# A reordered attention and expert pipeline, with idle matmuls in its first part

## What was changed

- The lists are reordered. The keys of a chunk (two scans, a reciprocal and a product on VectorE), the range sums on ScalarE and the queries on GpSimd, which were tied to the A1 step of the chunk before, get steps of their own, D. In BACK, D and V2 and S2 now come first. The X steps stand closer together, and A2 of the last chunk of each half stands before its last K tiles. Q (the last split of the squares) stands apart from the V tile.
- `after` has two buffers and `qd` three; the keys wait for the state of two chunks before, not of one.
- In LAST, w_in is split in the W steps, high part on ScalarE, low part on VectorE (both were VectorE's); Y splits the first x of the second network, Z splits w_out. H1 moves behind V5.
- In the first batch, the low parts of w_k go from GpSimd to VectorE, and each weight has its own semaphore; the zeroing of raw0 and of the probs goes from VectorE to GpSimd; the loads of the first chunks are ordered ahead of those of the weights.
- In the first batch TensorE does idle matmuls of the identity with itself (128 x 128, float32) behind the steps in WARMING, into the last bank; they are 68, and nothing reads them.

```diff
-FRONT = [("R", 0), ("A1", 3), ("R", 1), ("R", 2), ("A2", 3), ("K", 0), ("K", 1), ("A1", 4),
-         ("K", 2), ("K", 3), ("A2", 4), ("K", 4), ("K", 5), ("A1", 5), ("K", 6), ("K", 7), ("A2", 5), ("V", 0),
-         ("X", 6), ("X", 7), ("V", 1), ("X", 8), ("X", 9), ("V", 2), ("X", 10), ("X", 11), ("S", 2)]
-BACK = [("R", 3), ("R", 4), ("R", 5), ("K", 8), ("A1", 0), ("K", 9), ("K", 10), ("A2", 0), ("K", 11), ("A1", 1),
-        ("K", 12), ("K", 13), ("A2", 1), ("K", 14), ("A1", 2), ("K", 15), ("V", 3), ("A2", 2), ("X", 0), ("V", 4),
-        ("X", 1), ("X", 2), ("X", 3), ("V", 5), ("X", 4), ("X", 5), ("S", 5)]
+FRONT = [("R", 0), ("A1", 3), ("R", 1), ("R", 2), ("D", 4), ("A2", 3), ("K", 0), ("K", 1), ("A1", 4), ("K", 2),
+         ("D", 5), ("A2", 4), ("K", 3), ("K", 4), ("A1", 5), ("K", 5), ("A2", 5), ("K", 6), ("K", 7), ("Q", 7),
+         ("X", 6), ("X", 7), ("X", 8), ("V", 0), ("X", 9), ("X", 10), ("X", 11), ("V", 1)]
+BACK = [("D", 0), ("V", 2), ("S", 2), ("R", 3), ("R", 4), ("R", 5), ("K", 8), ("K", 9), ("A1", 0), ("K", 10), ("D", 1),
+        ("A2", 0), ("K", 11), ("A1", 1), ("K", 12), ("D", 2), ("A2", 1), ("K", 13), ("A1", 2), ("K", 14), ("D", 3),
+        ("A2", 2), ("K", 15), ("Q", 15), ("X", 0), ("X", 1), ("X", 2), ("V", 3), ("X", 3), ("X", 4), ("X", 5),
+        ("V", 4), ("V", 5), ("S", 5)]
-START = [(kind, c) for c in range(NC // 2) for kind in ("A1", "A2")] + [("X", m) for m in range(6)]
+START = [("D", 0), ("D", 1), ("A1", 0), ("D", 2), ("A2", 0), ("A1", 1), ("D", 3), ("A2", 1), ("A1", 2), ("A2", 2)]
+START += [("X", m) for m in range(6)]
...
+LAST[LAST.index(("K", 11)):LAST.index(("K", 11))] = [("W", 0)]
+LAST[LAST.index(("K", 12)):LAST.index(("K", 12))] = [("W", 1)]
+LAST[LAST.index(("K", 13)):LAST.index(("K", 13))] = [("W", 2)]
+LAST[LAST.index(("V", 3)):LAST.index(("V", 3))] = [("Y", 0)]
+LAST += [("V", 4), ("Z", 0), ("H", 0), ("V", 5), ("S", 5), ("H", 1)]
...
+WARMING = {("D", 0): 30, ("A1", 0): 4, ("A1", 1): 4, ("A1", 2): 4, ("A2", 2): 26}
...
-                    hold(dve, state_done, b, NC - 1, c - 1 if c >= 1 else 0)
+                    hold(dve, state_done, b, NC - 1, max(c - 2, 0))
+                    hold(dve, knat_ps, b, NC - 1, c - 1 if c >= 2 else 0)
...
-                    hold(dve, y_done, b, NC, c - 1)
+                    hold(dve, y_done, b, NC, c - 2)
                     hold(dve, seeds_done, b, NC, c + 2)
-                    nc.vector.tensor_tensor_scan(row(qd[i]), before, row(seeds), 1.0,
+                    nc.vector.tensor_tensor_scan(row(qd[c % 3]), before, row(seeds), 1.0,
...
+                def warm(n):
+
+                    for _ in range(n):
+                        nc.tensor.matmul(ps_mm[NBANK - 1][:, 0:P], ident[:, :], ident[:, :], start=True, stop=True)
...
+                        if attends and isinstance(b, int):
+                            warm(WARMING.get((kind, n), 0))
```

More of the change, by code:

```diff
@@ L42 @@
 DVE_LOWS = tuple(range(NX))
-WEIGHT_STEPS = {("A2", 0): (0, 1, 2), ("A2", 1): (3, 4, 5), ("R", 0): (6, 7), ("R", 1): (8, 9), ("R", 2): (10, 11),
+WEIGHT_STEPS = {("A1", 1): (0, 1, 2), ("A1", 2): (3, 4, 5), ("R", 0): (6, 7), ("R", 1): (8, 9), ("R", 2): (10, 11),
                 ("K", 0): (12, 13)}
-WEIGHTS_FOR = {("R", 0): GD, ("K", 0): 2 * GD, ("V", 0): 2 * GD + GF, ("X", 6): 2 * GD + GF}
-SECOND_STEPS = {9: 0, 10: 1, 12: 2, 13: 3}
+WEIGHTS_FOR = {("R", 0): (0, GD), ("K", 0): (1, GD), ("V", 0): (2, GF), ("X", 6): (2, GF), ("Q", 0): (2, 2)}
 NH = B * GF
 NGS = 3
-LAST = [step for step in BACK if step[0] in "RKVS" and step not in (("V", 4), ("V", 5), ("S", 5))]
-LAST += [("H", 0), ("V", 4), ("H", 1), ("V", 5), ("S", 5)]
+LAST = [step for step in BACK if step[0] in "RKVSQ" and step not in (("V", 4), ("V", 5), ("S", 5))]
+LAST[LAST.index(("K", 11)):LAST.index(("K", 11))] = [("W", 0)]
[3 more added lines that the diff above has]
+LAST += [("V", 4), ("Z", 0), ("H", 0), ("V", 5), ("S", 5), ("H", 1)]
 HEAD = 2
@@ L97, in batch @@
     def batch(b, kind, n):
-        half = n // GF if kind == "K" else n // GD
-        return B if b is None else b if half else later(b)
+        half = n // GF if kind in "KQ" else n // GD
+        return B if b is None else b if half or (kind, n) in (("V", 2), ("S", 2)) else later(b)
     def row(t):
@@ L151, in network @@
                 vpad = [sb(f"vpad{i}", [P, NP, 2, PE2]) for i in range(2)]
-                after = sb("after", [ROWS, NP, GAP])
+                after = [sb(f"after{i}", [ROWS, NP, GAP]) for i in range(2)]
                 seeds = sb("seeds", [ROWS, NP, GAP])
                 starts = sb("starts", [ROWS, NP, GAP])
-                qd = [sb(f"qd{i}", [ROWS, NP, GAP]) for i in range(2)]
+                qd = [sb(f"qd{i}", [ROWS, NP, GAP]) for i in range(3)]
                 kd = [sb(f"kd{i}", [ROWS, NP, CH]) for i in range(2)]
@@ L251, in network @@
             w_hi_done = sem("w_hi_done")
-            w_lo_done = sem("w_lo_done")
+            w_lo_done = [sem(f"w_lo_done{i}") for i in range(3)]
             gaps = attention("gaps")
+            raw0_zeros = attention("raw0_zeros")
             excess_done = attention("excess_done")
@@ L266, in network @@
             probs_done = attention("probs_done")
+            probs_zeros = attention("probs_zeros")
             update_done = attention("update_done")
@@ L332, in load @@
                     hold(sp, vpad_done, b, NC, c - 2)
-                    for a in range(2):
+                    for a in (1, 0):
+                        if isinstance(b, int) and c < 3 and a == 0:
+                            sp.wait_ge(gaps, c + 1)
+                            sp.wait_ge(raw0_zeros, 1)
                         sp.dma_start(raw[i][64 * a:64 * a + D, :, :, 0:CH], qka[b, c, a]).then_inc(raw_in[i], 16)
@@ L350, in _ @@
                     for c in range(NC):
-                        if c < 3:
-                            sp.wait_ge(gaps, c + 1)
                         load(0, c)
-                        if c == 1:
+                        if c == 2:
                             sp.dma_start(mus[:, :, :], mu).then_inc(mu_in, 16)
                             weights(wr)
-                        if c == 2:
                             weights(wk)
+                        if c == 3:
                             weights(wv)
@@ L405, in _ @@
             def _(pool):
+                if attends:
+                    nc.gpsimd.memset(raw[0][32:64, 0:3:2, :, 0:CH], 0.0).then_inc(raw0_zeros, 1)
+                    pool.wait_ge(raw0_zeros, 1)
                 nc.gpsimd.memset(xT[:, :, 0:1], 0.0).then_inc(consts, 1)
@@ L415, in _ @@
                     for s in state:
-                        nc.gpsimd.memset(s[:, :, :], 0.0)
+                        last = nc.gpsimd.memset(s[:, :, :], 0.0)
+                    last.then_inc(consts, 1)
                     for t in vpad:
-                        last = nc.gpsimd.memset(t[:, :, :, :], 0.0)
-                    last.then_inc(consts, 1)
+                        nc.gpsimd.memset(t[:, :, :, :], 0.0)
+                    for t in probs:
+                        last = nc.gpsimd.memset(t[:, :, :], 0.0)
+                    last.then_inc(probs_zeros, 1)
                 for s in stored:
@@ L443, in run @@
                 def run(b, steps):
[L444 to L447, removed]
                     for kind, n in steps:
-                        if att and kind == "A1" and n + 1 < NC:
-                            queries(b, n + 1)
-                        if first:
+                        if attends and kind == "D":
+                            queries(b, n)
+                        if isinstance(b, int):
                             for m in WEIGHT_STEPS.get((kind, n), ()):
-                                w_low(m)
+                                if LAND[m][0] is not wk:
+                                    w_low(m)
                 run(0, START + FRONT)
@@ L501, in mix_high @@
                     if isinstance(b, int) and m == 6:
-                        act.wait_ge(w_lo_done, WEIGHTS_FOR["X", m])
+                        act.wait_ge(w_lo_done[WEIGHTS_FOR["X", m][0]], WEIGHTS_FOR["X", m][1])
                     nc.scalar.activation(xm[r][0][:, g, half * TW:(half + 1) * TW], mix[m % NMIX][:, :],
@@ L541, in x_high, with wi_high @@
                     nc.scalar.activation(xs[b % 2][0][:, g, :], x2[:, g, :], ACT.Copy).then_inc(xs_hi, 1)
+                def wi_high(g):
+                    if g == 0:
+                        act.wait_ge(wi_in, 16 * GD)
+                        act.wait_ge(tile_done, NT * B + PLACE["R", 5] + 1)
+                    nc.scalar.activation(wi[0][:, g, :], stage2[:, g * FF:(g + 1) * FF], ACT.Copy).then_inc(w2_hi, 1)
                 def wo_high(g):
@@ L592, in run @@
                     att = b is not None and attends
-                    if att and first:
-                        excess(b, 0)
                     for kind, n in steps:
@@ L599, in run @@
                         if att:
+                            if kind == "D":
```

(83 more changed lines are left out.)

12 lines of the change are left out of this document (6 added, 6 removed).

## The program it belongs to

```python
for t in range(S):                                   # attention
    state = alpha[:, :, t, :, None] * state + np.einsum('bhd,bhe->bhde', k[:, :, t], v[:, :, t])
    y[:, :, t] = np.einsum('bhd,bhde->bhe', q[:, :, t], state)
x = y as (batch, seq, 384)
x_prev = x shifted by one step                       # first network
xk = mu_k * x + (1.0 - mu_k) * x_prev
xr = mu_r * x + (1.0 - mu_r) * x_prev
x = 1.0 / (1.0 + np.exp(-(xr @ w_r))) * (np.maximum(xk @ w_k, 0.0) ** 2 @ w_v)
h = np.maximum(x @ w_in, 0.0)                        # second network
conv_out[:, t] = conv_w[0] * h[:, t-1] + conv_w[1] * h[:, t] + conv_w[2] * h[:, t+1]
out = h / (1.0 + np.exp(-conv_out)) @ w_out
```

## Where the time went without the edit

| what | value |
|---|---|
| median of 3 runs | 644.59 us |
| the profiled execution | 644.79 us |
| its span in the trace | 643.1 us |
| TensorE busy | 578.4 us, 90% |
| VectorE busy | 454.2 us, 71% |
| ScalarE busy | 360.8 us, 56% |
| GpSimd busy | 88.8 us, 14% |
| mean granted clock of TensorE | 0.962 |

### Its profile

How to read it: one execution, slowest core, us unless ns; L and a number is a source line. 1 busy time by engine, 2 the same in 40 slices (tenths; PEclk the granted TensorE clock), 3 DMA queues, 4 the chain that set the end, 5 groups by cost and what they waited for, 6 DMA issues and landing times.

```text
span 643.1 us, 10850 instructions
## 1 busy us (share of the span) xinstructions
PE 578.4 (90%) x3690; PEld 561.7 (87%) x3690; DVE 454.2 (71%) x663; ACT 360.8 (56%) x788; POOL 88.8 (14%) x105
## 2 busy tenths in 40 slices
PE   0756998979998979998979999699999999999994
PEld 1756988979998979998979999599999999999993
DVE  7767966976757977757977755756767767767662
ACT  1458664737664737655727654635556666656551
POOL 3451601320301320301310300000000000000000
PEclk9877999989999989999989999889999999999997
DMA  8972330523330523330521005500201202002002
GB/s 141 278 109 39 62 61 27 88 50 87 60 65 24 94 41 86 61 61 29 93 37 49 0 12 197 170 21 19 74 1 73 75 1 74 0 1 75 1 0 76
DMA packets 44438, 40.41 MB, mean 63 GB/s; under 512 B 2800, under 2 KB 42096, under 8 KB 44400
## 3 DMA queue, kind: packets, MB, share of 16 engines
q1 hardware_dynamic: 40944, 35.22, 24.8%
q10 hardware_dynamic: 3456, 4.72, 2.1%
HBM read 30.49 MB, written 9.44 MB: 62 GB/s over the span
## 4 chain that ended last, share of the span: by engine, by line
PE 37%; DVE 28%; ACT 14%; issue 10%; DMA 2%; SPq 1%; DVEq 0%; ACTq 0%
PE ps_mm L89 9%; PE ps_mm L91 8%; PE ps_mm L90 8%; DVE cv L800 5%; DVE gate L808 5%; DVE cv L803 4%; ACT cv L563 4%; DVE sqs L767 4%; ACT gate L569 4%; ACT h L555 2%; PE ps_y L940 2%; PE ps_y L941 2%; PE ps_y L942 2%; PE ps_scores L913 2%; DVE sq L762 2%
## 5 line engine op out<-in xcount | busy, mean ns | idle before, releaser
L485 ACT ACTIVATE xT<-ps_y 32x128 f32<-32x128 f32 (+2 forms) x216 | 58.1, 269 | 61.7 <-PE ps_y L942 55.6
L89 PE MATMUL ps_mm<-sqs,wv 128*128 128x384 f32 x192 | 67.8, 353 | 18.0 <-DVE sqs L767 17.4
L89 PE MATMUL ps_mm<-xm_k,wk 128*128 128x384 f32 x192 | 67.2, 350 | 0.0
L767 DVE TENSOR_TENSOR sqs<-sq,sqs 128x384 fp32r<-128x384 f32 x64 | 52.5, 823 | 20.3 <-ACT sqs L511 19.9
L91 PE MATMUL ps_mm<-sqs,wv 128*128 128x384 f32 x192 | 65.7, 342 | 0.0
L90 PE MATMUL ps_mm<-sqs,wv 128*128 128x384 f32 x192 | 65.4, 341 | 0.0
L91 PE MATMUL ps_mm<-xm_k,wk 128*128 128x384 f32 x192 | 64.5, 336 | 0.0
L90 PE MATMUL ps_mm<-xm_k,wk 128*128 128x384 f32 x192 | 64.4, 336 | 0.0
L434 POOL TENSOR_TENSOR qd<-raw,qd 112x512 f32<-112x512 f32 x24 | 28.7, 1197 | 255.4 <-DVE qd L714 255.4
L569 ACT ACTIVATE gate<-cv 128x768 f32<-128x768 f32 x32 | 27.1, 847 | 61.6 <-DVE cv L803 56.3
L89 PEld LDWEIGHTS ps_mm<-sqs,wv 128*128 128x128 f32 x192 | 36.5, 190 | 22.9 <-DVE sqs L767 22.8
(11 more groups left out here) (135 smaller groups left out, 1656.2 us busy)
## 6 DMA issues: line engine op xcount, KB each, us to landing
raw<-in_qka SPq DMA_DIRECT2D x48, 288.0 KB, 5.5
vraw<-in_v SPq DMA_DIRECT2D x24, 192.0 KB, 2.4
x_scratch<-rs ACTq DMA_DIRECT2D x24, 192.0 KB, 1.9
x<-x_scratch SPq DMA_DIRECT2D x12, 384.0 KB, 4.4
out_y<-ys SPq DMA_DIRECT2D x24, 192.0 KB, 2.1
sq_landing<-in_w_k SPq DMA_DIRECT2D x3, 512.0 KB, 9.4
stage<-in_w_in SPq DMA_DIRECT2D x3, 512.0 KB, 5.1
stage<-in_w_out SPq DMA_DIRECT2D x8, 192.0 KB, 3.2
```

Of the source, the lines that this page charges most:

```text
L89: nc.tensor.matmul(out_ap, w_hi, x_hi, start=first, stop=False)
L485: last = nc.scalar.activation(xT[q0:q0 + rows, g, 1 + c * CH:1 + (c + 1) * CH], ps_y[r0:r0 + rows, p * CH:(p + 1) * CH], ACT.Copy)
L767: nc.vector.tensor_tensor(sqs[1][:, n % GF, :], sq[n % 2][:, :], sqs[0][:, n % GF, :].bitcast(f32), ALU.subtract).then_inc(sq_lo, 1)
```

## Timing with the edit

Run time went down by 3.3%.

The changed kernel takes 623.03 us (median of 4 runs, 622.57 to 624.3), against 643.9 us of the kernel before in the same runs. The ratio is 0.9673, with a 95% interval of 0.964 to 0.9705: faster by about 21 us. The profiled execution has a span of 621.2 us (before 643.1) and a mean granted clock of 0.985 (before 0.962).

A forecast was written before the change was run, and what follows sets the result against it. The prediction took TensorE to bound most of the kernel, with VectorE setting the pace in part of each batch. It summed 11 + 7 + 4 - 1 = 21 us off 644.6, predicting 623 us, 8 times in 10 between 612 and 636.

The forecast's parts named there:

- the loop over the batches: In the 33 us stretch of each batch where VectorE sets the pace: about 11 us back over three batches.
- the end of the first network: Where the first network ends, moving the w_in and w_out splits off the path: 7 us of roughly 9 back.
- the start: Before the first R tile: earlier keys, zeroing on GpSimd and idle matmuls give perhaps 4 us, minus 1.
- what the forecast named first: At the first network's end: VectorE stands behind the 5.9 us load of w_in.
- a late load of w_out: At the first network's end: the 4.2 us load of w_out starts only once w_in is split.
- 3 to 4 us of the 5.5 back per batch: In the loop, of TensorE's 5.5 us idle per batch, 3 to 4 us come back: about 11 us in all.
- VectorE is busy for 30 of 33 us there: In the loop's 33 us stretch, VectorE is at 30, sets the pace, and the change takes no work off it.
- The 1 us set against the gain of the start: At the start: VectorE gets the w_k split, and 30 idle matmuls may outlast the first scores' readiness: minus 1 us.
- the idle matmuls fill the gap before the first R tile: At the start: idle matmuls should fill TensorE's 7.3 us gap at no cost, part of perhaps 4 us.

## Review

### Why the prediction was right, and where its terms were not

The forecast of 623 us and the measured 623.03 agree to the microsecond by luck: it is a sum in which the errors cancelled. The forecast had three terms: the loop over the batches at 11 us, the end of the first network at 7 and the start at 3 (4 less 1). The traces, between instructions that both kernels have, show 4.7, 9.8 and 7.4. The first and the last of these are good to some 2 us: a second profile of the old start and loop, that of the kernel before with the new end alone, had a start shorter by 2.3 us and a loop longer by 2.4.

- **The main cause is the end of the first network.** The new end alone, put into the kernel before, took 636.05 us against 645.5 beside it, ratio 0.9859 (0.9827 to 0.9892): 9 of the 21 us. The forecast had the place and the kind right: TensorE was busy for 4.7 of 11.5 us there and ran at half speed behind it. It missized the term, 7 for 9.8. From the timeline of the kernel before:

```profile
398.61 0.69 DVE L786 CAST wi<-stage 128x1024 fp32r<-128x1024 f32 x1 [1.51 <-DMA stage<-in_w_in]
...
412.78 0.45 PE L89 MATMUL ps_mm<-sqs,wv 128*128 128x384 f32 x1 [3.71 <-DVE sqs L767]
...
419.20 0.69 PE L89 MATMUL ps_mm<-sqs,wv 128*128 128x384 f32 x1 [2.84 <-DVE sqs L767]
```

  TensorE has two long waits there, 3.71 and 2.84 us, both for low parts of the squares. Ahead of the first, VectorE is late: it stands 1.51 us for the load of w_in, makes both halves of its split (1.9 us a block, three blocks), and splits the first x (2.69 us from 409.09 us on) before it comes to the low part that TensorE waits for. The load is what the forecast named first. Ahead of the second stands what it had only as a late load of w_out: ScalarE's split of w_out, eight blocks in 3.4 us, is in its queue ahead of the high part of the last squares, and has to wait for a load that itself waits for w_in's split. From the timelines of the kernel before and of the kernel after:

```profile
414.73 3.41 ACT L547 ACTIVATE wo<-stage 128x384 fp32r<-128x384 f32 x8 [0.79 <-DMA stage<-in_w_out]
418.05 0.51 ACT L511 ACTIVATE sqs<-sq 128x384 fp32r<-128x384 f32 x1
```

```profile
398.63 0.53 ACT L525 ACTIVATE sqs<-sq 128x384 fp32r<-128x384 f32 x1 [0.61 <-DVE sq L784]
...
403.57 3.42 ACT L567 ACTIVATE wo<-stage 128x384 fp32r<-128x384 f32 x8 [2.20 <-DVE rs L796]
```

  The last square was ready for its split 3.5 us before 418.05 us (VectorE squared it from 413.96 us on, in 0.56 us). After the change it is split first, and w_out behind the product of V3, where TensorE waits for neither. The Trainium skill (TensorE: Matmul & The Clock Gate, in its section on how the array is built) calls ScalarE and VectorE strict first-in, first-out queues; the two orders above agree. In the changed kernel, with the splits of w_in and of the first x put back to their early places, the time was 624.6 us, and with the split of w_out and the H steps back as well 629.37. So w_out's place, with the H steps, is worth some 5 us and w_in's 1 to 2. But in both of these runs w_in has landed before its split, as in the changed kernel, and the first wait does not come back (at most 0.35 us there). In the kernel before with the new end alone, where the load of w_in is issued as late as before (391.84 us), TensorE has neither wait. What removed the first wait was not taken apart further, and some 3 of the 9.8 us are in neither of the two runs. Of the 12.4 us that this stretch got shorter, some 3.1 are H1, which only moved behind it.
- **The loop was forecast too large, 11 us for 4.7.** The step that failed is "3 to 4 us of the 5.5 back per batch". Those 5.5 us were two waits of TensorE, 1.91 us before the first scores and 3.55 us before the V tile behind the three chunks. From the timeline of the kernel before:

```profile
110.31 1.16 PE L913 MATMUL ps_scores<-qd,kd 48*128 48x128 f32 x16 [1.91 <-issue]
...
138.84 0.44 PE L89 MATMUL ps_mm<-sqs,wv 128*128 128x384 f32 x1 [3.55 <-DVE sqs L767]
```

  The change removes the first, since the keys of the first chunk now stand ahead of a V tile, and leaves 0.28 us of the second; with the order of before put back the second is 3.58 us again. But a wait of 1.93 us came up before the scores of the next chunk, 0.8 to 1.0 us before those of the third, and 1.5 us in the front half. In time, the kernel with that order took 626.62 us (ratio 0.9703, 0.9664 to 0.9743, against 0.9673, 0.964 to 0.9705, for the change as a whole): 2 to 4 us, with intervals that overlap, and 3.0 us over the three rounds in the profiles. With the keys of chunk 1 two tiles earlier still it took 623.96, nothing gained: the wait before those scores was gone and one of 1.99 us stood before the output ahead of them. The forecast read the reason itself, that VectorE is busy for 30 of 33 us there and that the change takes nothing off it, and then reckoned as if TensorE's gap were free to be filled.
- **The start was forecast too small, 3 us for 7.4.** The idle matmuls are not the reason: without them the kernel took 625.22 us (ratio 0.9694, 0.9663 to 0.9724), a point 1.4 us higher with overlapping intervals, and its first R tile started at 47.18 us, even earlier than the 47.70 with them; before, it was 53.70. Which of the other changes of the start gave how much was not run. The traces show one place, and it is the fault of the end once more: the change also moves the splits of w_r and w_k from behind the A2 steps to behind the A1 steps. Before, ScalarE split w_k ahead of the short copy of the key product (`knat`) that TensorE's update of the state needs. From the timelines of the kernel before and of the kernel after:

```profile
37.43 2.95 ACT L536 ACTIVATE wk<-sq_landing 128x1024 fp32r<-128x1024 f32 x3
...
40.41 0.54 ACT L477 ACTIVATE knat<-ps_knat 128x448 f32<-128x448 f32 x1
...
41.05 1.78 PE L930 MATMUL ps_update<-vraw,knat 128*112 128x96 f32 x8 [4.62 <-issue]
```

```profile
35.58 0.54 ACT L491 ACTIVATE knat<-ps_knat 128x448 f32<-128x448 f32 x1
36.02 2.94 ACT L550 ACTIVATE wk<-sq_landing 128x1024 fp32r<-128x1024 f32 x3
...
36.23 1.00 PE L951 MATMUL ps_update<-vraw,knat 128*112 128x96 f32 x8 [0.75 <-POOL vpad L457]
```

  The update starts 4.8 us earlier after the change. Its chunk's scores stand 1.85 us earlier (34.73 and 32.88), and TensorE's wait behind them is 0.75 us in place of 4.62, with 1.07 us of idle matmuls beside it. The kernel before with the new end alone, which has the old start, waits 4.64 us there too. So this place makes some 3 of the 6.0 us by which the first R tile starts earlier (an estimate from these starts, which no run tests). GpSimd's split of w_k, 7.06 us from 38.57 us on, which VectorE now does in 3.48 us, is not on that path: in the kernel before VectorE still waits 1.42 us for ScalarE before it mixes the first block.
- The 1 us set against the gain of the start was for VectorE's split of w_k and for idle matmuls that end late. The idle matmuls do end late: the first scores start at 12.85 us with them, and without them they are ready at 12.07. What the split of w_k cost there, no run shows.
- The forecast that the idle matmuls fill the gap before the first R tile held: 7.3 us idle became 1.4, and the tile ran at full speed. The lower clock between 20 and 35 us stayed (a granted clock of 0.77 in both).

### What to carry to other kernels

A split or copy of a late weight must not stand in an engine's queue ahead of small work that the bottleneck is waiting for; look for a `DMA` followed by a long run of one engine and then by a short instruction in the chain, and move the short one ahead. Where the engine that feeds the bottleneck is itself 90% busy, as VectorE is here, reordering can move the wait along its queue, and the bottleneck's idle time is not what it gives back: here 4.7 us, of 5.5 idle in each of three rounds. A total that comes out right does not show that its terms did: compare the two traces at instructions that both have, and two profiles of the same code, to see how far such a difference can be trusted.

### What the runs showed of the hardware

The same VectorE product of state (48 x 192) took 632 ns on average before and 992 ns after (40 of each), while the sum before it (one operand in PSUM) stayed at 351 and 345 ns. The long ones are those under GpSimd's products. From the timeline of the kernel after (VectorE and GpSimd, start, length):

```profile
111.56 0.70 DVE L754 COPY grown<-ps_update 48x192 f32<-48x192 f32 x2
111.72 1.09 POOL L449 TENSOR_TENSOR qd<-raw,qd 112x512 f32<-112x512 f32 x1 [13.01 <-DVE qd L734]
112.29 1.95 DVE L762 TENSOR_TENSOR state<-grown,after 48x192 f32<-48x192 f32 x2
112.76 0.59 POOL L455 TENSOR_TENSOR vpad<-vraw,ones 128x192 f32<-128x192 f32 x1
...
113.31 0.71 POOL L457 TENSOR_TENSOR vpad<-vraw,ones 128x192 f32<-128x192 f32 x1
```

And of the kernel before, in the same place of the round, with GpSimd idle since 119.1 us:

```profile
120.20 0.72 DVE L740 TENSOR_TENSOR state<-grown,after 48x192 f32<-48x192 f32 x2
```

The pair takes 1.95 us in place of 0.72, and ends with GpSimd's work. At the start it took 4.81 us, from 21.43 to 26.2, under GpSimd's products and its split of w_r. The kernel before has one such case too, 4.71 us from 43.63 us on, under GpSimd's split of w_k and its products. The Trainium skill (SBUF — State Buffer, the section on its two separate sides) says that VectorE and GpSimd share a pair of ports that one of them holds for a whole instruction, and that a VectorE instruction with two inputs in SBUF is held up by GpSimd's reads; the rows agree, down to the sum with an input in PSUM that kept its time. Over the kernel the cost did not go away but moved: the low parts of the squares (L767 before, L789 after) fell from 823 to 565 ns on average, 16.3 us in all, and the state products grew by 14.4 us. It moved with the order of the steps: with the order of before put back, the low parts took 836 ns and the state products 564. With the keys of chunk 1 two tiles earlier, the pair of state products behind them took 0.72 us again (at 205.26 us) and a low part of the squares 1.48 us, under GpSimd's products, and the time stayed (623.96 us). How much of the loop's missing gain this makes was not tested.
